# The opening of a tanh feed-forward layer in another order: slices of the folded input weights, and the halves of g

**Profile.** One profiled execution on the slowest core, in us unless ns is written; L12 is line 12 of the kernel. 1 busy time (PEld: TensorE's weight loads), 2 busy tenths in 40 slices (PEclk: granted clock), 3 DMA queues, 4 the chain that ended last, 5 costly groups with the idle time before them and its releaser, 6 DMA issues.

```text
span 469.9 us, 9836 instructions
## 1 busy us (share of the span) xinstructions
PE 453.7 (97%) x3551; PEld 362.5 (77%) x3551; DVE 349.2 (74%) x776; ACT 352.6 (75%) x675; POOL 167.4 (36%) x230
## 2 busy tenths in 40 slices
PE   8899999999999999999998989899999999999996
PEld 6788888898888988979997434366687888888885
DVE  4677677677777677776764518359999999999992
ACT  6687888888878788787772118068899999999961
POOL 4242452525516236063000100015465464537430
PEclk9899999999999999999999999999999999999999
DMA  8228337274381752713909999970000200020002
GB/s 304 68 56 303 93 111 272 48 247 157 80 302 35 230 181 50 249 35 115 368 3 327 386 387 386 387 275 1 1 0 1 89 3 1 1 89 1 1 0 91
DMA packets 32784, 67.38 MB, mean 143 GB/s; under 512 B 2656, under 2 KB 4576, under 8 KB 32736
## 3 DMA queue, kind: packets, MB, share of 16 engines
q1 hardware_dynamic: 32512, 66.59, 41.7%
q10 hardware_dynamic: 224, 0.16, 0.1%
HBM read 58.09 MB, written 3.15 MB: 130 GB/s over the span
## 4 chain that ended last, share of the span: by engine, by line
PE 90%; DVE 4%; DMA 3%; ACT 1%; issue 1%; POOL 0%; DVEq 0%; ACTq 0%; POOLq 0%
PE b L954 15%; PE b L939 14%; PE b L1127 9%; PE b L928 9%; PE b L1129 9%; PE b L1128 9%; PE b L929 7%; DMA ring_b<-in_w 3%; PE b L1051 3%; PE b L911 3%; PE b L968 2%; PE b L1114 2%; PE b L1091 2%; PE b L990 1%; PE b L970 1%; PE b L1008 1%
## 5 line engine op out<-in xcount | busy, mean ns | idle before, releaser
L699 DVE TENSOR_REDUCE st<-b 128x1 f32<-128x768 f32 x96 | 91.4, 952 | 59.1 <-PE b L929 59.0
L441 POOL TENSOR_TENSOR uu<-uu,sq 128x256 f32<-128x256 f32 x94 | 76.0, 830 | 107.4 <-ACT uu L562 107.4
L484 ACT ACTIVATE probs<-b,st 128x768 f32<-128x768 f32 x96 | 94.9, 988 | 11.0 <-DVE st L702 7.7
L495 ACT ACTIVATE pt<-b 128x512 f32<-128x512 f32 x96 | 56.8, 592 | 37.5 <-PE b L939 37.5
L939 PE MATMUL b<-const,probs 128*128 128x128 f32 x576 | 79.9, 275 | 0.5 <-ACT pt L495 0.5
L928 PE MATMUL b<-qk 96*128 96x384 f32 x192 | 74.5, 388 | 2.7 <-DVE qk L653 1.5
L1127 PE MATMUL b<-woh,gh 128*128 128x512 f32 x192 | 75.5, 393 | 1.0 <-DVE gl_b L828 0.7
L1128 PE MATMUL b<-wol,gh 128*128 128x512 f32 x192 | 74.8, 390 | 0.0
L939 PEld LDWEIGHTS b<-const,probs 128*128 128x128 f32 x576 | 67.6, 142 | 6.3 <-issue 0.9
L402 POOL TENSOR_TENSOR qk<-raw,qk 64x256 fp32r<-64x256 f32 x48 | 33.8, 727 | 100.5 <-ACT qk L454 100.5
L929 PE MATMUL b<-qk 128*128 128x384 f32 x192 | 65.7, 342 | 0.0
(11 more groups left out here) (130 smaller groups left out, 787.7 us busy)
## 6 DMA issues: line engine op xcount, KB each, us to landing
ring<-in_w SPq DMA_DIRECT2D x16, 1024.0 KB, 9.5
ring_b<-in_w SPq DMA_DIRECT2D x13, 1024.0 KB, 11.6
raw<-in_k SPq DMA_DIRECT2D x16, 384.0 KB, 3.9
raw<-in_q SPq DMA_DIRECT2D x16, 384.0 KB, 4.2
wo_raw<-in_w_out SPq DMA_DIRECT2D x1, 4096.0 KB, 14.9
win<-in_w_in SPq DMA_DIRECT2D x4, 1024.0 KB, 14.3
ring_x<-in_w SPq DMA_DIRECT2D x3, 1024.0 KB, 9.4
out_tiles<-ost SPq DMA_DIRECT2D x12, 256.0 KB, 2.8
```

What stands on the lines that cost most here:

```text
L441: ins = pool.tensor_tensor(uu[:, r, cols], uu[:, r, cols], sq[:, r, cols], ALU.mult)
L484: act.activation(probs[:, h].rearrange("p (a n) -> p a n", a=2), score[h][:, :].rearrange("p (a n) -> p a n", a=2)[:, :, 0:HALF], ACT.Exp, ...
L495: act.activation(pt[:, n % 2, h, 0:PT_A], ptp[:, 0:PT_A], ACT.Copy).then_inc(pt_a, 1)
L699: dve.tensor_reduce(neg, score[h][:, :].rearrange("p (a n) -> p a n", a=2)[:, :, 0:HALF], AX.XY, ALU.max, negate=True).then_inc(max_done, 1)
```

**Starting point.**

| | before |
|---|---|
| median of 3 runs | 471.69 us (470.88 to 472.03) |
| profiled execution: time, span | 471.68 us, 469.9 us |
| TensorE matmul busy | 453.7 us (97%) |
| VectorE busy | 349.2 us (74%) |
| ScalarE busy | 352.6 us (75%) |
| GpSimd busy | 167.4 us (36%) |
| mean granted TensorE clock | 0.996 |

**Task.**

```python
# moe: c = softmax(logits) (1536 x 32), slot_out (32 x 512)
x = c @ slot_out
# feed-forward: w_in (512 x 2048), w_out (2048 x 512)
h = x @ w_in
g = h - np.tanh(h)
return g @ w_out
```

**Patch.**

- ScalarE: the high halves of slices 2 and 3 of wst are made within turn 1, between the series and the mask, in place of after turn 0. The high halves of the wide slices are made at the same place within turns 2, 4 and 9. The copies of parts 2 and 3 come after turns 3 and 6, in place of 4 and 7. `high(1)` comes after turn 3 (before: after turn 2) and `high(2)` within turn 4.
- VectorE: `low(J-1)` stands in turn J from J = 4 on, between the merge and the last subtraction (before: `low(J-2)`, between the first operation and the merge). The low halves of slices of wst move too.
- TensorE: the 20 idle turns are gone; `hidden(3)` comes ahead of the first fold; part 2 and its fold come ahead of `products(1)`, part 3 ahead of `products(2)`, its fold ahead of `products(5)`; `hidden` runs four steps ahead from J = 1.

```diff
--- before.py
+++ after.py
@@ -47,7 +47,6 @@
 AHEAD = 5
 RING3 = 12
 COPY_AT = 4
-LAG = 2
 QA, QB, KA, KB = range(4)
 NPAIR = TILES
 UNIT_ALL = UNITS * PAIRS
@@ -242,12 +241,6 @@
             return tile[rows, par, kind, h]
 
         STEPS = CHUNKS * FT
-
-        def lagged(J):
-
-            if J in (1, 2):
-                return J - 1
-            return J - LAG if J >= LAG + 2 else None
 
         def bits_of(pair, h):
 
@@ -558,10 +551,17 @@
                 act.activation(sq[:, r], h, ACT.Square).then_inc(sq_done, 1)
                 if J:
                     act.activation(th[:, r], h, ACT.Tanh)
+                if J == 4:
+                    high(2)
                 act.wait_ge(sq_done, J + 1)
                 act.activation(uu[:, r], sq[:, r], ACT.Copy, scale=C5, bias=C3).then_inc(qq_done, 1)
                 if J == 0:
                     act.activation(th[:, r], h, ACT.Tanh).then_inc(first_tanh, 1)
+                if J == 1:
+                    first_hi(2)
+                    first_hi(3)
+                if J in (2, 4, 9):
+                    split_hi({2: 1, 4: 2, 9: 3}[J])
                 act.activation(mk[:, r], sq[:, r], ACT.Relu, scale=1.0, bias=small[:, 255:256]).then_inc(mk_done, 1)
 
             def high(J):
@@ -614,20 +614,13 @@
                         act.wait_ge(out_stored, (c - 1) * 64)
                     copy_out(c - 1)
                 elementwise(J)
-                if J == 0:
-                    first_hi(2)
-                    first_hi(3)
-                if J == 2:
-                    split_hi(1)
-                if J in (4, 7):
-                    copy_part(2 if J == 4 else 3)
-                if J == 5:
-                    split_hi(2)
-                if lagged(J) is not None:
-                    high(lagged(J))
-                if J == 9:
-                    split_hi(3)
-            for J in range(STEPS - LAG, STEPS):
+                if J == 1:
+                    high(0)
+                if J >= 3 and J != 4:
+                    high(J - 2)
+                if J in (3, 6):
+                    copy_part(2 if J == 3 else 3)
+            for J in range(STEPS - 2, STEPS):
                 high(J)
             act.wait_ge(out_stored, (CHUNKS - 1) * 64)
             copy_out(CHUNKS - 1)
@@ -839,15 +832,14 @@
                 else:
                     dve.wait_ge(uu_done, J)
                 dve.scalar_tensor_tensor(gg[:, r], uu[:, r], 1.0, h, ALU.add, ALU.mult).then_inc(tt_done, 1)
-                if J == 0:
-                    first_lo(2)
-                    first_lo(3)
-                if J > 2 and lagged(J) is not None:
-                    low(lagged(J))
                 dve.wait_ge(mk_done, J + 1)
                 dve.wait_ge(tt_done, J + 1)
                 dve.memset(small[0:1, 254:255], 0.0)
                 dve.copy_predicated(gg[:, r], mk[:, r].bitcast(I32), th[:, r]).then_inc(cp_done, 1)
+                if J == 1:
+                    split_lo(1)
+                if J >= 4:
+                    low(J - 1)
                 dve.wait_ge(cp_done, J + 1)
                 dve.tensor_tensor(gg[:, r], h, gg[:, r], ALU.subtract).then_inc(g_done, 1)
 
@@ -880,17 +872,15 @@
             for J in range(STEPS):
                 tanh_and_g(J)
                 if J == 0:
+                    first_lo(2)
+                    first_lo(3)
                     copy_part()
                     low(0)
-                if J == 1:
-                    split_lo(1)
-                    low(1)
-                if J == 5:
-                    split_lo(2)
-                if J == 9:
-                    split_lo(3)
-            for J in range(STEPS - LAG, STEPS):
-                low(J)
+                if J in (3, 8):
+                    split_lo(2 if J == 3 else 3)
+                if J in (2, 3):
+                    low(J - 1)
+            low(STEPS - 1)
             dve.wait_ge(out_stored, (CHUNKS - 1) * 64)
             copy_out(CHUNKS - 1)
 
@@ -1161,24 +1151,22 @@
             hidden(0)
             first_columns(2)
             hidden(1)
+            parts(1)
             first_columns(3)
-            parts(1)
             hidden(2)
-            keep_warm(10)
+            hidden(3)
             fold_parts(1)
-            keep_warm(10)
-            hidden(3)
             for J in range(STEPS):
-                if J in (1, 2):
-                    hidden(J + 3)
                 if J == 1:
+                    hidden(4)
                     parts(2)
-                if J == 4:
+                    fold_parts(2)
+                if J == 5:
+                    fold_parts(3)
+                if 1 <= J <= 8:
+                    hidden(J + 4)
+                if J == 2:
                     parts(3)
-                if J in (2, 5):
-                    fold_parts(2 if J == 2 else 3)
-                if 2 <= J <= 8:
-                    hidden(J + 4)
                 if J >= 8 and J + AHEAD < STEPS:
                     hidden(J + AHEAD)
                 products(J)
```

**Predicted.** The prediction took TensorE to bound the time from the first product on. Being 0.6 + 1.0 = 1.6 us ahead at products(2), give or take some tenths, became a 1.7 us gain: 471.7 - 1.7 = 470.0 us, range 468.6 to 472.0.

**After the run.** Run time stayed within half a per cent, down by 0.42%.

The changed kernel takes 469.39 us (median of 21 runs), against 471.78 us for the kernel before on the same chips. The ratio is 0.9958, with a 95% interval of 0.9947 to 0.9970, which is 2.0 us less (1.4 to 2.5) than 471.78 us; the two medians lie 2.4 us apart. The profiled execution has a span of 468.8 us.

What follows compares the result with a forecast made beforehand.

Steps and rivals of the forecast that it cites:

- The bound: TensorE bounds the time from the first product to the end, so what the opening gains should last to the end.
- The idle turns: Opening, TensorE: without the ten idle turns from 317.13 us, products(0) can start near 317.0 us, about 1.4 us sooner.
- Step 1: Start of products(1): near 323.0 us against 322.5 before, behind a later high(1) and fold, losing all of the first gain.
- Step 2: Start of products(2): near 327.0 us against 327.59, with part 3 already done, 0.6 + 1.0 = 1.6 us ahead.
- the sum: Opening: 1.6 us ahead at products(2), next steps add or lose some tenths; taken as a gain of 1.7 us.
- The rival: Steps 1 to 5: late high(J-1) holds up hidden turns, 0.6 us each, 3.0 us lost, 473.0 us; slower given 0.13.

**Why the time came inside the range, and what the prediction missed.**

**The main cause.** The kernel before took 471.78 us and the changed one 469.39 us, 2.0 us less by the ratio (1.4 to 2.5). The gain needs two of its parts together: the new opening order, and the low halves of g one step behind. (Turn J of VectorE makes g of step J; one behind, it also makes the low half of step J-1, two behind that of step J-2. The times of steps below are starts of `products(J)` in the traces, counted from the first product of the first slice of wst.) With the low halves put back two steps behind in the changed kernel it took 472.58 us, ratio 1.0005 to the kernel before (0.9993 to 1.0018). With the low halves alone moved in the kernel before it took 472.52 us, ratio 1.0003 (0.9989 to 1.0017). What the new place of the low half does is to keep VectorE's merge and low half, for the most part, out of the way of GpSimd's multiplication of the series. In the opening it is the merge that gains: between 324 and 348 us, in the new opening, it had a median of 1287 ns with the low half ahead of it, and 768 ns with the low half behind it. Over the layer the low halves gain more: from the kernel before to the changed one their busy time fell from 39.7 to 34.9 us, that of the merges from 42.8 to 41.0 us. With GpSimd's series cut to 32 of 512 columns, both places gave nearly the same kernel, 469.45 us two behind and 469.07 us one behind, and from the first slice to the end 158.67 and 158.63 us, where they were 2.25 us apart with the full series. The new opening by itself was worth 0.79 us at step 4, with the low halves two behind; which of the moved parts, folds and weight splits gives this was not tested apart.

**Where the clash lies.** Of VectorE's four operations per turn, the merge (mask and tanh) and the low half (g and its high half) read everything from SBUF, and only these two grew, from 0.76 and 0.68 us to as much as 1.36 and 1.24 us. The first operation and the last subtraction take one operand from a PSUM bank; they took 0.67 to 0.69 us in all 48 turns of both kernels. Over the layer, 12 merges took more than 1.0 us before and 4 after; with the new opening but the low half ahead, 15. The Trainium skill, SBUF — State Buffer, "Who interferes with whom", says that a VectorE instruction with two SBUF inputs contends with a GpSimd instruction that reads SBUF, and that one with at most one SBUF input, outside the 2-port perf modes, does not; the trace agrees, for `copy_predicated` and `tensor_tensor` on one side, and for the two operations with a PSUM operand on the other. In the old order such a clash reached TensorE here (timeline of the kernel before):

```profile
350.10 1.22 DVE L828 TENSOR_TENSOR gl_b<-gg,gh 128x512 fp32r<-128x512 f32 x1
...
351.47 0.47 PE L1127 MATMUL b<-woh,gh 128*128 128x512 f32 x1
...
353.78 0.88 DVE L828 TENSOR_TENSOR gl_b<-gg,gh 128x512 fp32r<-128x512 f32 x1
...
354.80 0.47 PE L1127 MATMUL b<-woh,gh 128*128 128x512 f32 x1
```

The low half ended at 351.32 us and the products that need it started at 351.47; the next one ended at 354.66 us, and its products started at 354.80. From step 8 to step 12 the kernel before took 0.65 us longer than the changed kernel, and from step 20 to 22 and from 36 to 38, where ScalarE also copies an output chunk, 0.15 us each.

**The bound.** The prediction said that TensorE bounds the time from the first product on, and that what the opening gains lasts to the end. TensorE was indeed busy for 40.00 of 40 us between 360 and 400 us, and there the bound nearly held: the changed kernel's lead over the kernel before grew by 0.15 us. It failed between steps 4 and 12. The new opening with the low half two steps behind was 0.79 us ahead at step 6 and level at step 8; VectorE was busy for 23.36 us of the 24 between 324 and 348 us. With GpSimd's series cut to 32 columns and the low half in the same place, the lead was 2.00 us at step 6 and at step 8, so what took it away was the longer merges or the later series, not TensorE. A full TensorE in a later stretch does not show that it bounds the steps before.

**The idle turns.** The prediction gave the removal of the idle turns (`keep_warm`, whose result nobody reads) 1.4 us at the first product. Counted from the first slice, products(0) did start 1.39 us sooner. With all 20 removed alone from the kernel before, however, the gain was too small for the runs to resolve: ratio 0.9994 (0.9981 to 1.0008), and 0.4 us in the traces. The first product started at the same time: TensorE stood still for 1.89 us ahead of the first fold, its granted clock was then 0.50 for about three microseconds, and the two passes of the fold took 2.07 us, against 1.12 us in the changed kernel. With ten of them put back in the changed kernel the ratio was 0.9962 against 0.9958, and the trace ended 0.49 us later. So the idle turns are not where most of the gain comes from.

**Step 1.** The prediction had `products(1)` at 323.0 us, 0.5 us later than before; counted from the first slice it came 1.33 us later than before (15.58 against 14.25 us), so this step was sized 0.8 us too short. The prediction took `high(1)`, ScalarE's high half of step 1, as what the copy of part 2, and behind it the fold, would wait for. `high(1)` came on time: 321.91 us in the changed kernel, whose first slice starts 1.27 us later, is 320.64 us in the time of the trace before, where it was put near 321. What the copy waited for was part 2 itself, for 0.73 us, and part 2 stood in TensorE's queue behind a hidden turn that waited for VectorE. The timeline and the chain of waits of the changed kernel:

```profile
318.96 1.26 DVE L838 COPY_PREDICATED gg<-mk,th 128x512 f32<-128x512 int32 x1
...
320.25 0.69 DVE L863 TENSOR_TENSOR wst<-b,wst 64x512 fp32r<-64x512 f32 x1
...
320.97 0.69 DVE L844 TENSOR_TENSOR gg<-b,gg 128x512 f32<-128x512 f32 x1
...
321.72 0.50 PE L1104 MATMUL b<-cst,wst 128*128 128x512 f32 x1 [0.28 <-DVE gg L844]
```

```profile
322.22 1.04 PE b L1137 x8
...
323.28 0.61 ACT pcs L594
...
323.93 1.12 PE b L1143 x2
```

The merge of turn 1 took 1.26 us beside GpSimd, a weight split stood between it and the last subtraction, and `hidden(4)` waited for that subtraction. Part 2, its copy and its fold then follow each other, and the fold starts at 322.66 us in the time of the trace before, in place of 322.1. From the fold to `products(1)` it took 1.20 us in place of the 0.9 us between the two predicted times. With GpSimd's series cut to 32 columns, `products(1)` started 0.50 us sooner (15.08 us).

**Step 2 and the sum.** The prediction had `products(2)` start 0.6 us sooner than before, with part 3, 1.0 us of work, already done, together 1.6 us ahead, and took a gain of 1.7 us. It started 0.34 us later than before, with that part done, so about 0.7 us ahead in work. At step 4, where both orders have done the same parts, the lead was 1.33 us. The rest of the 2.4 us in the traces came from terms that the sum put at nothing: 0.1 us up to step 8 and 1.0 us between steps 8 and 38, where the old order had merges and low halves beside GpSimd. The opening was over-counted by 0.3 us at step 4 and the later steps were not counted, so the two errors partly cancelled. That the predicted gain of 1.7 us is so near the measured 2.0 us (1.4 to 2.5) is in part luck: the sum had no term for the clash with GpSimd, and with the low halves put back two steps behind, where the clash stays, the new opening gained nothing that the runs resolve.

**The rival.** The way to a slower time was a late high half that holds the low half, now ahead of the last subtraction, and with it the hidden turns; at 0.6 us in each of steps 1 to 5 it would have cost 3.0 us. In the changed kernel TensorE waited for the last subtraction once, for 0.28 us, and that wait, shown above, was behind a slow merge and a weight split in turn 1, where no low half stands ahead of the subtraction. The danger was real in another form: with only the low half moved in the old opening, part 3 waited 0.76 us for a split of the weights that now stood behind a low half of 1.22 us.

**What to carry to other kernels.**

When an instruction of one shape has two durations in the trace, look at what GpSimd does at that time before you look at the order of waits: moving the operations with two SBUF operands next to each other, into GpSimd's pause, was what made the new place of the low half worth 2.25 us here; with GpSimd's work cut, the earlier result alone was worth 0.04 us. Two parts of a change can each be worth nothing that shows alone and 2 us together, so a part that shows no gain in the old schedule is not yet refuted. Judge idle matmuls by the granted clock of the stretch behind them: without them it stayed at 1.00 here where two hidden turns had moved into the gap, and was 0.50 where TensorE stood still.

**What was not expected of the hardware.**

- A wait of 1.89 us on TensorE was followed by a granted clock of 0.50 from about 317 to 320 us; in the changed kernel the longest wait in this stretch was 1.52 us, and the clock stayed at 1.00.
- `copy_predicated` of 128x512 took 0.73 to 0.77 us while GpSimd rested and up to 1.36 us beside its multiplication; GpSimd's own 128x256 multiplication had a median of 0.74 us between 324 and 348 us of the changed kernel and took up to 1.29 us there.
